# A down product split between two forms: half with stationary weights, half by token

**Profiler page.** How to read it: one execution, slowest core, us unless ns; L and a number is a source line. 1 busy time by engine, 2 the same in 40 slices (tenths; PEclk the granted TensorE clock), 3 DMA queues, 4 the chain that set the end, 5 groups by cost and what they waited for, 6 DMA issues and landing times.

```text
span 1300.8 us, 19218 instructions
## 1 busy us (share of the span) xinstructions
PE 1265.8 (97%) x6376; PEld 1094.9 (84%) x6376; DVE 892.6 (69%) x1337; ACT 728.7 (56%) x1331; POOL 391.9 (30%) x301
## 2 busy tenths in 40 slices
PE   2999999999999999999999999999999999999998
PEld 2788888888888888888877899999999999999998
DVE  8887787778877787778854655665555655665554
ACT  2354344444444344444445777777777777777776
POOL 5700000000000000000213555555555555555555
PEclk8999999999999999999999999999999999999999
DMA  8311110101011110100110100011101100011100
GB/s 233 125 59 37 49 47 32 54 30 54 24 54 45 39 54 24 54 30 24 57 49 25 50 23 27 36 36 36 36 24 36 36 22 26 36 36 36 36 1 25
DMA packets 16501, 57.29 MB, mean 44 GB/s; under 512 B 1636, under 2 KB 5346, under 8 KB 16352
## 3 DMA queue, kind: packets, MB, share of 16 engines
q1 hardware_dynamic: 16480, 57.01, 12.7%
HBM read 38.13 MB, written 18.87 MB: 44 GB/s over the span
## 4 chain that ended last, share of the span: by engine, by line
PE 91%; DVE 6%; issue 2%; ACT 1%; DMA 1%; SPq 0%; DVEq 0%; ACTq 0%
PE up L703 52%; PE acc L742 14%; PE acc L741 7%; PE acc L720 3%; PE acc L718 3%; PE acc L719 3%; PE acc L721 3%; PE acc L722 3%; DVE gl L581 1%; DVE mixed L504 1%; DVE hid L572 1%; PE acc L738 1%; DVE tap_b L500 1%; DVE tap_a L500 1%; PE up L749 1%
## 5 line engine op out<-in xcount | busy, mean ns | idle before, releaser
L328 POOL TENSOR_TENSOR gl<-hid,gh 128x512 fp32r<-128x512 f32 x256 | 329.3, 1287 | 259.0 <-ACT gh L431 259.0
L703 PE MATMUL up<-xT,w1h 128*128 128x512 f32 x1152 | 386.0, 389 | 0.0
L607 DVE SCALAR_TENSOR_TENSOR hid<-up,turns 128x512 f32<-128x512 f32 x256 | 176.9, 691 | 237.8 <-ACT turns L420 231.5
L703 PE MATMUL up<-xT,w1l 128*128 128x512 f32 x768 | 298.9, 389 | 0.0
L395 ACT ACTIVATE gh<-hid 128x512 fp32r<-128x512 f32 x192 | 121.4, 633 | 260.4 <-DVE hid L572 260.4
L703 PE MATMUL up<-xT,w2h 128*128 128x512 f32 x768 | 260.5, 393 | 3.0 <-DVE outs L548 3.0
L703 PEld LDWEIGHTS up<-xT,w1h 128*128 128x128 f32 x1152 | 216.2, 188 | 45.2
L420 ACT ACTIVATE turns<-up 128x512 int32<-128x512 f32 x256 | 154.3, 603 | 156.5 <-PE up L703 156.4
L572 DVE TENSOR_TENSOR hid<-hid,up 128x512 f32<-128x512 f32 x192 | 131.8, 686 | 103.0 <-PE up L703 101.5
L703 PE MATMUL up<-xT,w2l 128*128 128x512 f32 x512 | 201.4, 393 | 0.0
L321 POOL TENSOR_TENSOR w2l<-raw,w2h 128x512 fp32r<-128x512 f32 x8 | 13.2, 1655 | 590.4 <-ACT w2h L345 590.4
(11 more groups left out here) (82 smaller groups left out, 1585.1 us busy)
## 6 DMA issues: line engine op xcount, KB each, us to landing
xs<-in_x_dram SPq DMA_DIRECT2D x14, 960.0 KB
first_mlp_out<-outs SPq DMA_DIRECT2D x16, 768.0 KB, 3.3
xT<-first_mlp_out SPq DMA_DIRECT2D x16, 768.0 KB, 4.2
out_dram<-outs SPq DMA_DIRECT2D x16, 384.0 KB, 2.3
raw<-in_moe_w_out_dram SPq DMA_DIRECT2D x1, 1536.0 KB, 7.3
tapw<-in_weight_gen_dram SPq DMA_DIRECT2D x1, 1456.0 KB, 11.4
raw<-in_moe_w_out_dram SPq DMA_DIRECT2D x3, 384.0 KB, 8.6
raw<-in_moe_w_in_dram SPq DMA_DIRECT2D x4, 256.0 KB, 4.7
```

The source lines that it names most:

```text
L328: nc.gpsimd.tensor_tensor(gl[:, r, :], hid[:, r, :], gh[:, r, :], ALU.subtract).then_inc(lo2, 1)
L607: nc.vector.scalar_tensor_tensor(hid[:, r, :], up[:, f % 4, :], QUARTER, turns[:, f % 2, :], op0=ALU.add, op1=ALU.subtract).then_inc(frac_ ...
L703: ins = nc.tensor.matmul(dst, w, xT[:, parity, part, :], start=n == 0, stop=n == len(passes) - 1)
```

**Timings so far.**

| | us |
|---|---|
| time, median of 3 runs (1303.27 to 1304.48) | 1304.37 |
| profiled execution, its own time | 1302.94 |
| its span in the trace | 1300.8 |
| TensorE matmul busy (97% of the span) | 1265.8 |
| VectorE, ScalarE, GpSimd busy | 892.6, 728.7, 391.9 |
| one ScalarE operation of stage 2: `turns` (L420), cosine (L425), `gh` (L431) | 0.603, 0.629, 0.626 |
| one VectorE operation of stage 2: fraction (L607), product (L614) | 0.691, 0.677 |
| longest wait of the up passes of stage 2 (for VectorE, L548, between the stages) | 3.0 |

**Reference program.**

```python
x = attn(x, weight_gen).reshape(8192, 192)
x = (sigmoid(x @ w_gate) * (x @ w_val)) @ moe_w_out   # d_ff 1536
h = x @ w_in                                          # d_ff 2048
out = (h * cos(h)) @ moe2_w_out
```

**Modification.** The low columns of the weights against `gh` and the high columns against `gh`, for the first 128 outputs, become two matmuls a step with the weights stationary and all 512 tokens streamed into one bank (`a_high`). The last 64 outputs against `gh` become one matmul of 2 x 64 columns for each block of tokens, the `gl` products stay at 192 columns. In most steps the short matmuls are issued between the five up passes of a later block. At the end of a tile ScalarE copies `a_high` out, TensorE turns it back with four transposes, after the first up product of the next tile that is not in a step, and VectorE adds it to the rest. The scale by two pi moves into the product on VectorE. The wait of TensorE between the stages goes, one up product more is made ahead, and the output of the last tile of stage 1 is taken out before a block of stage 2 in the orders of ScalarE and VectorE.

```diff
+        a_high, a_turned = acc[:, 0, :], acc[:, 1, :].rearrange("p (j d) -> p j d", j=TJ)
+        by_token = [acc[:, 3 - n, :].rearrange("p (j d) -> p j d", j=2) for n in range(2)]
...
-                sp.wait_ge(acc_free, t * 4 + 2 * TILES + 8)
+                sp.wait_ge(y2_ready, t + 1)
...
-            def output2_lo(t):
-                for j in range(TJ):
...
-                    nc.scalar.activation(ylo[:, j, :], acc[:, j, D:2 * D], ACT.Copy,
-                                         scale=TWO_PI).then_inc(ylo_done, 1)
+            def output2_copy(t):
+                act.wait_ge(a_summed, t + 1)
+                nc.scalar.activation(a_out, a_high, ACT.Copy).then_inc(a_copied, 1)
...
+                output1_hi(t, u)
                 if last:
                     step2_start(2)
-                output1_hi(t, u)
...
-            def output2_sum(t):
...
-                    nc.vector.scalar_tensor_tensor(ysum[:, j, :], acc[:, j, 0:D], TWO_PI, ylo[:, j, :],
-                                                   op0=ALU.mult, op1=ALU.add).then_inc(acc_free, 1)
+            def output2_by_token(t):
                 dve.wait_ge(y_stored, t * 16 + 16 * (TILES + 1))
+                dve.wait_ge(down_done, (t + 1) * F2 + STEPS1)
+                for n in range(2):
+                    js = slice(2 * n, 2 * n + 2)
+                    nc.vector.tensor_copy(ysum[:, js, 0:P], by_token[n][:, :, 0:P]).then_inc(y2_low, 1)
+                    nc.vector.tensor_reduce(ysum[:, js, P:D],
+                                            by_token[n][:, :, P:].rearrange("p j (q d) -> p j d q", q=2),
+                                            AX.X, ALU.add).then_inc(acc_free, 1)
+            def output2_turned(t):
+                dve.wait_ge(y2_low, t * 2 + 2)
+                dve.wait_ge(a_back, t + 1)
+                nc.vector.tensor_tensor(ysum[:, :, 0:P], ysum[:, :, 0:P], a_turned, ALU.add).then_inc(y2_ready, 1)
...
-                nc.vector.tensor_tensor(hid[:, r, :], hid[:, r, :], up[:, f % 4, :],
-                                        ALU.mult).then_inc(prod2_done, 1)
+                nc.vector.scalar_tensor_tensor(hid[:, r, :], up[:, f % 4, :], TWO_PI, hid[:, r, :],
+                                               op0=ALU.mult, op1=ALU.mult).then_inc(prod2_done, 1)
...
+            def down2_high(f, q):
+                ins = nc.tensor.matmul(a_high, wo2_of(f)[:, q * D:q * D + P], gh[:, f % RING, :],
+                                       start=f == 0 and q == 0, stop=f == F2 - 1 and q == 1)
+                if f == F2 - 1 and q == 1:
+                    ins.then_inc(a_summed, 1)
...
+            def down2_last_64(t, f, j):
+                if f == 0 and j % 2 == 0:
+                    pe.wait_ge(acc_free, t * 2 + (2 * TILES + 3 + j // 2))
+                dst = by_token[j // 2][:, j % 2, P:].rearrange("p (q d) -> p q d", q=2)
+                w = wo2_of(f).rearrange("p (q d) -> p q d", q=2)[:, :, P:]
+                return nc.tensor.matmul(dst, token_block(gh, f, j), w, start=f == 0 and j % 2 == 0, stop=False)
+            def down2_low(f, j):
+                dst, w, g = by_token[j // 2][:, j % 2, 0:D], wo2_of(f)[:, 0:D], token_block(gl, f, j)
...
+                return nc.tensor.matmul(dst, g, w, start=False, stop=f == F2 - 1 and j % 2 == 1)
...
+            def turn_back(t):
+                pe.wait_ge(a_copied, t + 1)
+                for j in range(TJ):
+                    ins = nc.tensor.transpose(a_turned[:, j, :], a_out[:, j * P:(j + 1) * P], ident[:, :])
+                ins.then_inc(a_back, 1)
...
+            def up2_and_down2(t, f, ahead_t, ahead_u, ahead_f):
+                wait_up2(ahead_t, ahead_u, ahead_f)
+                wait_wo2(f)
+                for j in range(TJ):
+                    up2_pass(ahead_u, ahead_f, j)
+                    if j == 0:
+                        wait_high(t, f)
+                    down2_last_64(t, f, j)
+                up2_pass(ahead_u, ahead_f, 4)
+                wait_low(t, f)
+                down2_low(f, 0)
+                down2_high(f, 0)
+                down2_low(f, 1)
+                down2_high(f, 1)
+                down2_low(f, 2)
+                down2_low(f, 3).then_inc(down_done, 1)
...
             def segment2(t, u, last=False):
+                up2_and_down2(t, 0, t, u, LAG2 + 1)
+                down2(t, 1)
+                for f in range(2, F2):
+                    if f + LAG2 < F2:
+                        up2_and_down2(t, f, t, u, f + LAG2)
                     elif not last:
+                        up2_and_down2(t, f, t + 1, 1 - u, f + LAG2 - F2)
+                    else:
+                        down2(t, f)
+                if not last:
+                    up2(t + 1, 1 - u, LAG2)
+                turn_back(t)
...
+            up2(0, 0, 5)
-            pe.wait_ge(acc_free, 2 * TILES + 4)
```

More of the change, by code:

```diff
@@ L94, in mix_and_mlps @@
         yB = tap_a[:, :, :].rearrange("p j d -> p (j d)")[0:DB, 0:N]
-        ylo = tap_a
+        a_out = tap_a[:, :, :].rearrange("p j d -> p (j d)")[:, 0:N]
         tmax = tap_b[:, :, :].rearrange("p j d -> p (j d)")
@@ L168, in mix_and_mlps @@
         y1_ready = sem("y1_ready")
-        acc_block = sem("acc_block")
         down_done = sem("down_done")
-        ylo_done = sem("ylo_done")
+        a_summed = sem("a_summed")
+        a_copied = sem("a_copied")
+        a_back = sem("a_back")
+        y2_low = sem("y2_low")
+        y2_ready = sem("y2_ready")
         acc_free = sem("acc_free")
@@ L458, in segment2 @@
                     hi_of(j - 1, F2 - 1)
-                output2_lo(t)
+                output2_copy(t)
             act.wait_ge(consts, 1)
@@ L552, in output1_lo @@
                                         ALU.subtract).then_inc(y1_ready, 1)
-            def output2_sum(t):
+            def output2_by_token(t):
                 dve.wait_ge(y_stored, t * 16 + 16 * (TILES + 1))
-                for j in range(TJ):
-                    dve.wait_ge(ylo_done, t * TJ + (j + 1))
-                    nc.vector.scalar_tensor_tensor(ysum[:, j, :], acc[:, j, 0:D], TWO_PI, ylo[:, j, :],
-                                                   op0=ALU.mult, op1=ALU.add).then_inc(acc_free, 1)
+                dve.wait_ge(down_done, (t + 1) * F2 + STEPS1)
[9 more added lines that the diff above has]
+                nc.vector.tensor_tensor(ysum[:, :, 0:P], ysum[:, :, 0:P], a_turned, ALU.add).then_inc(y2_ready, 1)
             mix_at = {0: (0, 1, 2, 3), 1: (4,), 2: (5,), 3: (6, 7), 4: (8, 9), 5: (10, 11), 6: (12, 13),
@@ L597, in segment1 @@
                         step2_start(n + LAG1 - F1)
+                output1_lo(t, u)
                 if last:
                     step2_start(2)
-                output1_lo(t, u)
             def frac_of(t, f):
@@ L628, in segment2 @@
             def segment2(t, last=False):
[L629 to L635, removed]
+                for f in range(LAG2 + 1, F2):
+                    step2(t, f)
+                if not last:
+                    for f in range(LAG2):
+                        step2(t + 1, f)
+                else:
                     prod_of(TILES * F2 - 1, F2 - 1)
-                output2_sum(t)
+                output2_by_token(t)
+                if not last:
+                    step2(t + 1, LAG2)
+                output2_turned(t)
             for t in range(2):
@@ L689, in _ @@
             step2(0, 4)
+            step2(0, 5)
             with dve.Fori(0, TILES - 1) as t:
@@ L696, in _, with up_pass @@
         def _(pe):
-            def project_up(dst, parity, wh, wl, q, f):
[L699 to L704, removed]
+            def up_pass(dst, parity, wh, wl, q, f, n):
+                c, cols = f // CH, slice(f % CH * P, (f % CH + 1) * P)
+                w, part = ((wh[:, c, q, cols], 0), (wl[:, c, q, cols], 0), (wh[:, c, q, cols], 1),
+                           (wh[:, c, q + 1, cols], 2), (wl[:, c, q + 1, cols], 2))[n]
+                return nc.tensor.matmul(dst, w, xT[:, parity, part, :], start=n == 0, stop=n == 4)
+            def project_up(dst, parity, wh, wl, q, f):
+                for n in range(5):
+                    ins = up_pass(dst, parity, wh, wl, q, f, n)
                 return ins
@@ L722, in down1, with wo2_of @@
                 nc.tensor.matmul(b, b_both, gl[:, r, :], start=False, stop=stop).then_inc(down_done, 1)
-            def down2(t, f):
-                pe.wait_ge(lo2, t * F2 + (f + 1))
+            def wo2_of(f):
+                return wo2_chunk(f // CH)[:, f % CH, :]
+            def down2_high(f, q):
[3 more added lines that the diff above has]
+                    ins.then_inc(a_summed, 1)
@@ new lines, in token_block @@
+            def token_block(ring, f, j):
+                return ring[:, f % RING, j * P:(j + 1) * P]
+            def down2_last_64(t, f, j):
[4 more added lines that the diff above has]
+                return nc.tensor.matmul(dst, token_block(gh, f, j), w, start=f == 0 and j % 2 == 0, stop=False)
```

(67 more changed lines are left out.)

**Outcome.** The kernel now needs 5.7% more time.

The changed kernel takes 1,377.7 us (four runs, 1,375.57 to 1,381.68) against 1,304.03 us before: ratio 1.0568, 95% interval 1.0553 to 1.0583, 73.7 us slower. The span of the profiled execution grew by about as much, from 1,300.8 to 1,375.3 us. TensorE remains the bound: busy for 97% of the span, 89% of the chain that ended last.

The account below looks back on a forecast made before the run. TensorE was taken to bound the second stage, its matmuls following without a wait. Terms 51 + 7 + 6 - 3 gave +61 us; predicted 1,362 us, range 1,310 to 1,385.

Parts of the forecast that it names:

- the floor: Second stage's down product: each short matmul costs at least 0.11 us, set by the next weight load.
- 0.20 us on each of 256 steps: Second stage: ten down matmuls instead of eight cost 1.34 us a step, 0.20 more, 51 us in all.
- Short between long: Joined steps: a short matmul placed between long ones hides its own load, not that of the long one behind it.
- The end of a tile: Tile ends: four transposes add about 0.45 us, 7 us in 16 tiles; waiting for ScalarE's copy 0.4 us, 6 us.
- The 3 us that were to go between the stages: Between the stages: the 3.0 us wait goes, counted as 3 us less.
- The other side that I named: Down product: no floor, short matmuls between long ones cost columns plus 8 ns; 1,293 us; faster overall given 0.13.
- The 1,335 us: Down product: if only the 128-column matmuls escape the 0.11 us minimum, time near 1,335 us; no chance of its own.

**Why the prediction was right.**

The forecast was 1,362 us, 58 slower, from terms that summed to 61; it became 1,377.7, 73.7 slower. The direction and the mechanism held. The miss of some 13 us against the sum is mostly a term that was left out and one that was too large.

**The main cause is the weight load behind a short matmul.** A weight load brings the stationary operand of the next matmul into TensorE. The old down product made eight matmuls a step of 2,304 columns, four of them shorter (192 columns, 0.08 us) than the 0.11 us that the load behind them takes. The change streams the same 2,304 columns in ten, eight of them that short. I argued that each short one is paid at about 0.11 us whatever its columns (the floor), from the loads' starts: 0.11 us apart under a 192-column matmul, 0.18 under one of 384. Three runs show it. With 64 instead of 128 stationary columns loaded behind three of the four short matmuls that stand between the up passes of a step, the kernel took 1,343.0 us, 34.7 less, with not one streamed column fewer, and the distance from such a load to the next fell from 0.11 to 0.06 us. With the short matmuls' own weights halved instead it took 1,374.7; with 64 columns more in each it took 1,380.0. Neither can be told from 1,377.7. The Trainium skill, page "TensorE: Matmul & The Clock Gate", section "LDWEIGHTS (loading the stationary operand)", puts a load at about its columns over 1.2 in ns, 107 ns for 128 columns and 53 for 64; the traces agree, with loads 0.11 us apart for 128 and 0.06 for 64, though in the second case the short matmul's own 128 columns (0.053 us) set as much.

**A step: 0.20 us more, as forecast.** I had reckoned 0.20 us on each of 256 steps, 51 us in all. An ordinary step went from 2.29 to 2.49 us.

**Short between long does not hide the long one's load.** I had said that the position of a short matmul helps its own load, which was not exposed anyway. With the old order put back and the pieces kept, the kernel took 1,375.3 us, 2.4 less: its steps took 2.50 to 2.52 us instead of 2.49, its ends of tiles 0.4 us less.

**What was left out: the first step of a tile.** The forecast treated all steps alike and overlooked that in the first one each of the four `gl` products is cut into 128 and 64 columns. That makes four more short matmuls, and the first step takes 2.98 us, 0.69 over the old one instead of 0.20. Without the 64-column pieces a tile took 0.45 us less, 7 us in 16 (the whole kernel 1,368.6 us). The second step's down part also rose by more than reckoned, by 0.27 us instead of 0.20, because its first long matmul stands behind short ones; behind an up pass it takes 0.07 us less. Together these are 0.56 us a tile, 9 us, that the forecast did not have.

**The end of a tile was sized well.** I had added 0.45 us for four transposes and 0.4 for waiting on ScalarE's copy, 0.85 us a tile. It measured 0.76, and 0.94 at six ends: the up product ahead of the transposes starts 1.90 or 2.09 us before the first up pass behind them, and takes 1.14 itself. Both parts are about as I had them: with the old order put back, where the copy is done in time, the transposes follow that product at once and the end costs 0.40 us (0.50 at the six), so the wait is some 0.4 of it.

**The 3 us that were to go between the stages mostly came back.** The wait of 3.0 us for VectorE went, but the next two up products then waited 1.39 and 1.05 us for VectorE's products of h cos(h), which free their banks:

```profile
715.21 0.50 PE L717 MATMUL up<-xT,w2h 128*128 128x512 f32 x1 [1.39 <-DVE hid L626]
...
717.69 0.50 PE L717 MATMUL up<-xT,w2h 128*128 128x512 f32 x1 [1.05 <-DVE hid L626]
```

So that term was worth 0.6 us and not 3.

**The other side that I named**, no floor and 1,293 us, failed on its premise: the start of a matmul in the trace, 0.09 us behind the one of 192 columns, is not the time from which it streams. The pair of short and long took 0.34 us with 128 columns and with 192. The 1,335 us that I gave for the case that only the 128-column matmuls escape the floor does not come out of my terms: four a step at 0.061 instead of 0.11 us would take 50 us off 1,362 and leave about 1,312.

In sum, at 717.7 us, where the new kernel's first step begins, the two traces stand level: both start their seventh up product of stage 2 there. The whole excess lies behind it. (The first up pass of stage 2 starts at 704.3 us in the kernel before, so stage 2 fills its last 597 us and not 665.) There a tile of stage 2 takes 41.2 to 41.4 us against 36.60, about 74 us in 16 tiles. Of the 4.6 to 4.8 us, some 2.8 come from ordinary steps and 1.0 from the first two, both from matmuls shorter than the next load, and 0.8 to 0.9 from turning back. What the last tile costs at its end, where no up product covers the copy, was not separated by a run.

**What to carry to other kernels.**

Count not only the columns that TensorE streams but the matmuls that are shorter than the weight load behind them: here each was paid at about 0.11 us for a 128-column load, so splitting the same 2,304 columns into ten instead of eight pieces cost 0.20 us a step. A long neighbour hid the short matmul's own load, not the load that follows it, so reordering gained nothing in a step. Making the short pieces longer, from 128 to 192 columns, cost nothing, and halving the block that is loaded behind them gave back 0.05 us each. A distance between loads that does not change with the columns of the matmul above it is the sign of this floor. And look for the step that is built differently from the rest: here the first of each tile had four more such pieces. Where a difference is a few us in more than a thousand, read it from the distance of tiles in the trace and not from the total, which a stretch at a lower clock elsewhere can move as much.

**What the runs showed of the hardware.**

A weight load of 64 columns is recorded with 0.13 to 0.14 us, one of 128 with 0.19, and after a short matmul the next load could start 0.06 us later instead of 0.11. Recorded starts and durations of matmuls mislead here: a 512-column matmul behind a short one is recorded with 0.41 to 0.44 us instead of 0.39, and its start 0.06 to 0.09 us after that of the short one, while the sum of the pair stays at 0.34.

I had not expected that a granted clock would fall in different places of the two traces. The stretches below (columns: length, busy us and instructions by engine, granted clock, DMA share, GB/s) are from the kernel before, between the stages, and after it had waited 3.0 us:

```profile
716.00:718.50 2.50, 2.50 (x7) 1.95 (x6) 2.43 (x4) 2.48 (x6) 0.53 (x1) 0.50 0.71 292
```

and from the changed kernel, after the wait of 2.35 us for the last mixing of stage 1:

```profile
655.70:658.00 2.30, 2.30 (x8) 1.82 (x7) 1.75 (x3) 1.97 (x4) 0.61 (x2) 0.50 0.03 7
```

At 0.50, the level of 1.2 GHz, up passes start 0.43 us apart. (The 1.00 given for 605 to 1,290 us of the kernel before is a mean, in which this stretch does not show.) The kernel before had waited as long (2.34 us) at that second place and kept its full clock, 1.00, there; the changed kernel's two waits of 1.39 and 1.05 us between the stages brought no such fall. Yet with the old order put back, after the same two waits (1.40 and 1.04 us), the clock stood at 0.50 for some 9 us:

```profile
715.86 0.31 PE L760 MATMUL acc<-w1h,gh 128*128 128x128 f32 x1
...
716.50 0.31 PE L760 MATMUL acc<-w1h,gh 128*128 128x128 f32 x1
```

```profile
716.00:724.00 8.00, 8.00 (x31) 7.13 (x30) 2.99 (x5) 3.21 (x6) 3.83 (x3) 0.50 0.01 2
```

There the pair of short and long takes 0.64 us instead of 0.34, so at half the clock the floor of the load grows with the columns' time, from 0.11 to about 0.21. That fall made the first tile 4.4 us longer than the next ones (45.5 against 41.1). The fall in the kernel before cost about 1.7 us (ten up passes took 3.98 us instead of 2.27), the one in the changed kernel about 1.5 (its stage 2 began at 705.7 us, before at 704.3). These two nearly cancel and explain none of the 73.7 us. Whether a fall follows thus differed between executions with the same wait, and no run shows what decides it.
